# Expert feature order taken from blocks of 128, with the load and the transposes rearranged to match

**Profile.** The page is one execution under the profiler, slowest core; times in us unless marked ns, Lnnn a source line. Parts: engine busy times, 40 slices in busy tenths (PEclk is TensorE's granted clock), DMA queues, the critical chain, the costliest instruction groups (busy, mean ns, idle before and its releaser), DMA issues.

```text
span 1014.4 us, 15342 instructions
## 1 busy us (share of the span) xinstructions
PE 991.9 (98%) x6108; PEld 915.7 (90%) x6108; DVE 393.6 (39%) x956; ACT 333.7 (33%) x572; POOL 182.0 (18%) x162
## 2 busy tenths in 40 slices
PE   6999999999999999999999999999999999999995
PEld 5888989999998998998998999899898989898994
DVE  4455331411410420330334566627272645536320
ACT  1332332521512512511423443434243434343320
POOL 2765440010020020020020311110102021111202
PEclk9999999999999999999999999999999999999998
DMA  8986389520020020020028178274635546351403
GB/s 292 346 264 194 131 264 282 191 85 1 0 94 0 0 94 0 0 94 0 1 71 272 65 136 239 62 206 96 197 66 141 129 114 156 104 135 22 115 12 42
DMA packets 75081, 119.50 MB, mean 118 GB/s; under 512 B 14160, under 2 KB 43216, under 8 KB 73872
## 3 DMA queue, kind: packets, MB, share of 16 engines
q1 hardware_dynamic: 60160, 79.23, 25.6%
q0 software_dynamic: 12560, 35.55, 15.0%
q10 hardware_dynamic: 2304, 3.93, 1.0%
HBM read 89.78 MB, written 41.59 MB: 130 GB/s over the span
## 4 chain that ended last, share of the span: by engine, by line
PE 96%; SPq 1%; DMA 1%; issue 0%; POOLq 0%; ACT 0%; DVE 0%; ACTq 0%
PE bank L525 30%; PE bank L527 29%; PE bank L526 29%; PE bank L537 1%; PE bank L603 1%; PE bank L573 1%; PE bank L582 1%; DMA kv_in<-vn 1%; PE bank L558 1%; PE bank L595 1%; PE bank L575 1%; DMA result<-y_out,idx 0%; SPq L386 0%; SPq L378 0%; SPq L380 0%
## 5 line engine op out<-in xcount | busy, mean ns | idle before, releaser
L525 PE MATMUL bank<-x_hi,w_sb 128*128 128x384 f32 x576 | 195.4, 339 | 0.2 <-DVE x_lo L1034 0.2
L527 PE MATMUL bank<-x_hi,w_sb 128*128 128x384 f32 x576 | 192.7, 335 | 0.0
L526 PE MATMUL bank<-x_lo,w_sb 128*128 128x384 f32 x576 | 192.6, 334 | 0.0
L1476 POOL DMA_INDIRECT result<-y_out,idx x40 | 65.3, 1631 | 362.8 <-ACT y_out L944 244.4
L1034 DVE TENSOR_TENSOR h_raw<-bank,sig 128x384 f32<-128x384 f32 x64 | 35.7, 558 | 241.3 <-PE bank L527 241.3
L1460 POOL DMA_INDIRECT rows_scratch<-yt,slot_i x36 | 38.6, 1072 | 396.1 <-DVE slot_i L1142 386.9
L525 PEld LDWEIGHTS bank<-x_hi,w_sb 128*128 128x128 f32 x576 | 108.2, 188 | 1.2 <-issue 0.3
L526 PEld LDWEIGHTS bank<-x_lo,w_sb 128*128 128x128 f32 x576 | 108.2, 188 | 0.2
L527 PEld LDWEIGHTS bank<-x_hi,w_sb 128*128 128x128 f32 x576 | 108.1, 188 | 0.0
L525 PE MATMUL bank<-wo_hi,h_hi 128*128 128x512 f32 x216 | 86.5, 400 | 0.0
L525 PE MATMUL bank<-xa_hi,w_hi 128*128 128x384 f32 x256 | 85.8, 335 | 0.0
(11 more groups left out here) (156 smaller groups left out, 1794.1 us busy)
## 6 DMA issues: line engine op xcount, KB each, us to landing
w_in<-w SPq DMA_DIRECT2D x8, 2048.0 KB, 9.3
w_raw<-w SPq DMA_DIRECT2D x32, 512.0 KB, 7.4
rows_scratch<-pads POOLq DMA_DIRECT2D x8, 1290.0 KB, 26.4
xa_in<-rows_scratch SPq DMA_DIRECT2D x32, 192.0 KB, 6.7
result<-zeros POOLq DMA_DIRECT2D x1, 4864.0 KB, 51.6
qk_in<-qT SPq DMA_DIRECT2D x16, 288.0 KB, 3.6
qk_in<-kT SPq DMA_DIRECT2D x16, 288.0 KB, 4.5
kv_in<-kn SPq DMA_DIRECT2D x16, 256.0 KB, 4.8
```

What stands on the lines that cost most here:

```text
L525: pe.matmul(o, a_hi, b_hi, start=first, stop=False)
L526: pe.matmul(o, a_hi, b_lo, start=False, stop=False)
L527: return pe.matmul(o, a_lo, b_hi, start=False, stop=last)
L1476: pool.indirect_dma_start(out, bass.IndirectOffsetOnAxis(ap=idx[:, n:n + 1], axis=0), y_out[n % 3][:, :], None, compute_op=ALU.add,).then_ ...
```

**Timings so far.**

| what | value |
|---|---|
| median of 3 runs | 1016.23 us (1015.59 to 1019.15) |
| the profiled execution | 1016.23 us, its span 1014.4 us |
| TensorE (PE) busy | 991.9 us, 98% of the span |
| VectorE (DVE) busy | 393.6 us, 39% |
| ScalarE (ACT) busy | 333.7 us, 33% |
| GpSimd (POOL) busy | 182.0 us, 18% |
| HBM | 130 GB/s over the span |
| chain that ended last | PE 96%, SP's queue 1%, DMA 1% |

**Reference program.**

```python
def reference(q, k, v, ...):
    # attention: B, H, S, DH = 4, 8, 576, 64
    scores = 1 / sqrt(64) * q @ k.transpose
    x = (scores * gamma ** (i - j) if i >= j else 0) @ v          # -> x: (2304, 512)
    # gated MLP: w_gate, w_val (512, 1536), w_out (1536, 512)
    x = (sigmoid(x @ w_gate) * (x @ w_val)) @ w_out
    # experts: gate, noise weights (512, 8), w1 (8, 512, 1024), w2 (8, 1024, 512)
    noisy = x @ gate + log1p(exp(x @ noise_weights)) * noise
    top2, weights = the two largest of noisy, softmax over those two
    for e in range(8):
        for k in range(2):
            mask = top2[:, k] == e
            h = maximum(x[mask] @ w1[e], 0)
            out[mask] += weights[mask, k] * (h @ w2[e])
    return out
```

**Change tried.** There are three parts. The order of the features in the expert stage changes: before, partition p held rows 4p to 4p+3 of `w1`, one piece of 16 KB in one DMA, and the transposes read the token rows with a stride of four elements; now partition 32b+j holds rows 128b+32k+j for k = 0 to 3, in four DMAs of 32 partitions with pieces of 4 KB, and the transposes read the rows in their own order. In the program of SyncE the load of `w1` for expert e+2 goes ahead of the first half of the rows of that expert. At the change from the MLP to the experts, ScalarE does the three `xt_round` of expert 0 ahead of the first `yT_copy` of the last chunk (they stood around the second), and VectorE does the three `turn`, `xt_rest` and `meta` ahead of the four `w1_rest`.

```diff
--- before.py
+++ after.py
@@ -336,10 +336,6 @@
             return a.rearrange("p a (k i) -> p a k i", i=Q)
 
 
-        def interleaved(a):
-            return a.rearrange("p a (j k) -> p a k j", k=KB)
-
-
         def by_token(a):
             return a.rearrange("p k (a i) -> p a k i", i=Q)
 
@@ -444,7 +440,9 @@
 
 
             def load_w1(e):
-                sp.dma_start(w1_in[:, :, :], w1[e].rearrange("(p k) f -> p k f", k=KB)).then_inc(w1_dma, 16)
+                for b in range(P // Q):
+                    sp.dma_start(w1_in[Q * b:Q * b + Q, :, :],
+                                 w1[e, P * b:P * b + P, :].rearrange("(k j) f -> j k f", j=Q)).then_inc(w1_dma, 16)
 
             def load_w2(e):
                 for k in range(4):
@@ -485,9 +483,9 @@
                 if e + 1 < E:
                     load_half(e + 1, 1)
                 if e + 2 < E:
-                    load_half(e + 2, 0)
                     sp.wait_ge(w1_lo_ready, KB * (e + 2))
                     load_w1(e + 2)
+                    load_half(e + 2, 0)
                 if e + 1 < E:
                     sp.wait_ge(yc_ready, TE * (e + 1))
                     load_w2(e + 1)
@@ -512,8 +510,10 @@
                                      rows[bass.ds(at, P), P * b:P * b + P].rearrange("(a i) d -> i a d", i=Q)
                                      ).then_inc(over_row, 16)
                     sp.dma_start(meta_in[0][:, 0, :], rows[bass.ds(at, P), D:ROW]).then_inc(over_row, 16)
-                    sp.dma_start(w1_in[:, :, :], w1[exp, :, :].rearrange("(p k) f -> p k f", k=KB)
-                                 ).then_inc(over_w1, 16)
+                    for b in range(P // Q):
+                        sp.dma_start(w1_in[Q * b:Q * b + Q, :, :],
+                                     w1[exp, P * b:P * b + P, :].rearrange("(k j) f -> j k f", j=Q)
+                                     ).then_inc(over_w1, 16)
                     sp.dma_start(w2_raw[:, :, :], w2[exp, :, :].rearrange("(k p) f -> p k f", p=P)
                                  ).then_inc(over_w2, 16)
             sp.wait_ge(added, 16 * TILES)
@@ -890,6 +890,10 @@
 
             def output(c, last=False):
                 y_copy(c, 0)
+                if last:
+                    act.wait_ge(val_ready, FB * NCH)
+                    for t in range(3):
+                        xt_round(0, t)
                 yT_copy(c, 0)
                 if not last:
                     x_round(c + 1)
@@ -897,17 +901,11 @@
                     for k in range(KB):
                         w1_round(0, k)
                 y_copy(c, 1)
-                if last:
-                    act.wait_ge(val_ready, FB * NCH)
-                    xt_round(0, 0)
                 yT_copy(c, 1)
-                if last:
-                    xt_round(0, 1)
-                    xt_round(0, 2)
                 y_copy(c, 2)
 
             def w1_round(e, k):
-                act.wait_ge(w1_dma, 16 * e + 16)
+                act.wait_ge(w1_dma, 16 * P // Q * (e + 1))
                 if e:
                     act.wait_ge(hid_ready, 2 * EB * e)
                 act.copy(w1_hi[:, k, :], w1_in[:, k, :]).then_inc(w1_hi_ready, 1)
@@ -1011,7 +1009,7 @@
             with act.If(n_over > 0):
                 act.wait_ge(rows_added, TILES)
                 with act.Fori(0, n_over) as i:
-                    act.wait_ge(over_w1, 16 * i + 16)
+                    act.wait_ge(over_w1, 16 * P // Q * i + 16 * P // Q)
                     act.copy(w1_hi[:, :, :], w1_in[:, :, :]).then_inc(over_hi, 1)
                     act.wait_ge(over_w2, 16 * i + 16)
                     act.copy(w2_hi[:, :, :], w2_raw[:, :, :]).then_inc(over_hi, 1)
@@ -1188,7 +1186,8 @@
                 dve.wait_ge(landed[e % 2], 16 * HALF_DMAS * (e // 2 + 1))
                 if e:
                     dve.wait_ge(xt_lo_ready, TE * (e - 1) + t + 1)
-                dve.transpose(by_feature(turned(t)), interleaved(x[e % 2][:, a:a + 4, :])).then_inc(xt_ready, 1)
+                dve.transpose(turned(t).rearrange("p a d -> p (a d)"),
+                              x[e % 2][:, a:a + 4, :].rearrange("p a d -> p (a d)")).then_inc(xt_ready, 1)
 
             def xt_rest(e, t):
                 n = TE * e + t
@@ -1258,13 +1257,13 @@
             dve.wait_ge(room_step, 1)
             dve.tensor_scalar(er_last[:, 0:1], room[:, 0:1], 0.0, None, ALU.max).then_inc(room_step, 1)
             dve.wait_ge(room_step, 2)
-            for k in range(KB):
-                w1_rest(0, k)
             for t in range(3):
                 turn(0, t)
             for t in range(3):
                 xt_rest(0, t)
                 meta(0, t)
+            for k in range(KB):
+                w1_rest(0, k)
 
             at = [0]
             router(c, 0, at, er_last)
@@ -1373,7 +1372,8 @@
                     tok, w1_, w2_, e1 = (meta_in[0][:, 0, m - D:m - D + 1] for m in (META_TOK, META_W1, META_W2, META_E1))
                     dve.wait_ge(over_done, i + 1)
                     dve.wait_ge(over_row, 16 * HALF_DMAS * i + 16 * HALF_DMAS)
-                    dve.transpose(by_feature(turned(0)), interleaved(xa_in[0][:, 0:4, :])).then_inc(over_xt, 1)
+                    dve.transpose(turned(0).rearrange("p a d -> p (a d)"),
+                                  xa_in[0][:, 0:4, :].rearrange("p a d -> p (a d)")).then_inc(over_xt, 1)
                     dve.tensor_scalar(wa[:, 6:7], e1, e_i, w1_, ALU.is_equal, ALU.mult)
                     dve.tensor_scalar(wa[:, 7:8], e1, e_i, w2_, ALU.not_equal, ALU.mult
                                       ).then_inc(over_meta_step, 1)
```

**Predicted.** The prediction took TensorE to bound the kernel, busy 991.9 of 1014.4 us. With 0 taken off and a 1.8 us wait added at the first expert, it forecast 1018.0 us, between 1015.2 and 1022.5 us.

**After the run.** The edit cost 1.1% of the run time.

| | before | after |
|---|---|---|
| median | 1016.32 us (1015.59 to 1019.15, 4 runs) | 1027.08 us (1026.3 to 1030.74, 4 runs) |
| ratio, 95% interval | 1 | 1.0107 [1.0082, 1.0134] |
| span of the profiled execution | 1014.4 us | 1025.9 us |
| TensorE busy | 991.9 us | 995.8 us |
| VectorE busy | 393.6 us | 377.2 us |

The change made the kernel 1.07% slower, about 10.8 us. The page of after answers to the first row: TensorE has the same number of matmuls and is busy 3.9 us longer, VectorE 16.4 us shorter.

A forecast was written before the change was run, and what follows sets the result against it.

The forecast's parts named there:

- TensorE is the bound, nothing comes off the path: Whole kernel: TensorE busy 991.9 of 1014.4 us, no matmul removed; shorter transposes (3.05 us for three) run on VectorE: 0 off.
- ScalarE's copy of yT comes too late: First expert: three roundings go ahead of the copy, yT ready about 548.3 us, 1.8 us after TensorE asks for it.
- the landing of the rows: First expert: last DMA of rows issued at 535.95 us, median 6.2 us to land, 542.2 us, about 544 us by estimate.
- The allowance: Moves the rows' landing from 542.2 to about 544 us, for w1's two megabytes and four issues instead of one ahead.
- its strongest way to the other side: First expert: four 32-partition loads much slower, rows at 550 us, wait 8 us, 1024 us; slower by over 0.5% had 0.15.
- The experts after the first have their rows and weights early: Experts after the first: rows and weights arrive early; no time taken off or added for them.

**Why the prediction was wrong.**

The prediction was 1018.0 us: 1.8 us over before, all of it one wait of TensorE at the first expert. The kernel took 1027.08 us, 10.8 us over before.

The main cause is that wait and the lower clock behind it. At the first expert ScalarE's copy of yT, which TensorE's router product needs, now stands behind roundings that wait for rows from device memory, and these rows lie in the queue behind a load of `w1` that the change slowed by writing 32 partitions at a time. TensorE waited 5.06 us and then lost about 3.5 us more at half the clock, 8.56 us in all. The second cause is a wait of 2.7 us in expert 1, 3.27 us in all, where `w2` is issued behind the rows of expert 2. With the orders of ScalarE and VectorE put back alone the kernel took 1019.82 us, 7.3 us less than with the change; with SyncE's order in the loop over experts put back alone it took 1023.54 us, 3.5 us less. Together the two account for the 10.8 us.

- "TensorE is the bound, nothing comes off the path": right. The transposes fell from a median of 1.12 us to 0.70 us and VectorE is busy 16.4 us less, but TensorE took 57.52 us for expert 0 before and after, and in no kernel measured here was its stage at the first expert or its time from expert 1 on shorter than before.
- "ScalarE's copy of yT comes too late": the mechanism was right and its size wrong, 1.8 us forecast and 5.06 us measured. With the orders of ScalarE and VectorE put back alone, the stage from the last chunk's output to the first product of expert 0 took 27.57 us, as in the kernel before (36.13 us with the change).
- The step that failed is the landing of the rows, taken as about 544 us and measured at 548.1 us. The allowance was for more issues and for the two megabytes ahead, but 544.0 us is when the rows landed before the change: the sum had nothing for the change itself. Its row (6.2 us to landing) was a median over all experts; this transfer took 8.0 us before and 10.2 us after. What the change did is in the rate: the DMA engines moved 360 GB/s between 532 and 536 us before and 207 GB/s after. By these rates, and as an estimate, the 2.1 MB of `w1` take 5.8 and 10.1 us, which is the size of the miss.
- Luck hid a part of that miss. The sum priced the three transposes at the old 3.1 us, though it had said that the change shortens them; they took 1.9 us. The terms close: 1.8 us, 4.1 more for the landing, 1.2 less from there to the end of the copy, and 0.3 because TensorE asked that much sooner, make the 5.0 us.
- The prediction did name slow loads of 32 partitions, with rows at 550 us, a wait of 8 us and 1024 us, as its strongest way to the other side; it left them out of its sum and gave 0.15 to slower by over 0.5%. That is what happened. With the load put back to one DMA of 128 partitions and the three orders kept, the wait was 1.85 us, as the sum had it; even so the kernel took 1020.4 us and not 1018.0 us, since the clock fell behind this wait too (1.9 us).
- What in the load is slow was told apart by two more kernels with the changed orders and the old transposes, in one execution each: with four DMAs of 32 partitions and pieces of 16 KB the DMA engines moved 221 GB/s and TensorE waited 6.4 us; with four DMAs of 128 partitions and pieces of 4 KB they moved 337 GB/s and it waited 3.1 us. It is the partitions, and the pieces only little. The Trainium skill, page SBUF — State Buffer, section "Door 1: The DMA port swizzle", says that partitions 0 to 31 reach 8 of the 16 ports through which DMAs write SBUF, and gives 189 GB/s measured with 1 MiB and some 218 GB/s at most for them. The 207 and 221 GB/s of these traces, in which some bytes can be those of the rows, are near that; that it is the ports no run here shows. The same page, section "Can I just issue two DMAs to hit both halves?", says that two such transfers, one at partition 0 and one at partition 64, serialize; four in a row, here, moved 207 to 221 GB/s, about the rate that the first section gives for one.
- Put at nothing without a reason: the clock. The sum priced a wait by its length alone. After the wait of 5.06 us the clock was granted at 0.50 for nearly 7 us, which cost 3.5 us.
- "The experts after the first have their rows and weights early": wrong for `w2` of expert 1, and this term too was put at nothing. SyncE issues in the order of its program; the five DMAs of rows moved behind `w1` held it until 628.61 us, and `w2` was issued 4.7 us after the start of expert 1. In the kernel before it was issued 0.2 us after that start. With the order of these loads put back alone, the wait was gone. The slow load has its part in it: with one DMA of `w1` and the changed orders, `w2` was issued 2.7 us after the start of expert 1 and this wait was 0.3 us.
- The full wait for yT needs both, the copy behind the roundings and the rows behind `w1`. With ScalarE's order as changed but the rows of expert 0 issued ahead of `w1`, the rows landed at 537.4 us, the wait for yT was gone, and the kernel took 1021.31 us; 0.8 us came back as a wait behind the late `w1`.

What stays open: the new order of features without any change of order was not tried. With the orders of ScalarE and VectorE put back, TensorE's time up to the first expert was that of the kernel before, and with SyncE's order put back so was its time from expert 1 on; so I expect no loss from it, and see no row by which it would gain.

**What to carry to other kernels.**

Before a step that the bounding engine waits for is put behind a step that waits for a DMA, read when that DMA lands, from the transfers of that stretch and not from a median over the kernel, and put the urgent step first. If the change touches the load ahead of it in the queue, price that load anew. Here a load cut into blocks of 32 partitions moved its bytes at 207 to 221 GB/s, where 128 partitions gave 337 to 360, and all that stood behind it in the same queue was late by that; if the layout needs such blocks, issue ahead of it what is needed sooner. One engine's program of loads is an order of priority: each load moved forward moves the next one back.

**What the runs showed of the hardware.**

A short wait cost TensorE more than its length, and not in proportion. The waits between the last chunk's output and the first product of expert 0, one execution each, and what this stage took beyond the 27.57 us of the kernel before:

| wait of TensorE | stage longer by | beyond the wait | lowest granted clock of a stretch of 2 us behind it |
|---|---|---|---|
| 0.78 us (rows first) | 0.99 us | 0.2 us | 1.00 |
| 1.85 us (128 partitions, one DMA) | 3.73 us | 1.9 us | 0.51 |
| 3.06 us (128 partitions, 4 KB) | 6.55 us | 3.5 us | 0.50 |
| 4.97 us (SyncE's order in the loop put back) | 8.03 us | 3.1 us | 0.50 |
| 5.06 us (the change) | 8.56 us | 3.5 us | 0.50 |
| 6.45 us (32 partitions, 16 KB) | 10.17 us | 3.7 us | 0.50 |

After the wait of 1.85 us the clock was still at 1.00 between 552 and 554 us and fell only then, while TensorE was busy again:

```profile
552.00:554.00 2.00, 1.94 (x13) 1.00 0.01 4
554.00:556.00 2.00, 2.00 (x6) 0.51 0.00 0
556.00:558.00 2.00, 2.00 (x7) 0.64 0.00 0
```

The waits in expert 1, of 1.0 to 3.6 us in all and 2.6 us at most in one piece, left the clock at 1.00 in every kernel and cost 0.5 to 0.6 us beyond their sum. So the length of a wait alone did not decide whether the clock fell: 1.85 us at the first expert lowered it, 2.6 us in expert 1 did not. What else decides it stays open. A busy share of the DMA engines near 1 says nothing of their rate: they were busy for all of a stretch at 221 GB/s and nearly all of it at 337 GB/s. And VectorE's transpose of 128x512 elements took a median of 1.12 us when it read every fourth element and 0.70 us when it read them in order.
